# Spatial product of the second MLP in seven block products in place of eight

**Profiler page.** The page is one execution under the profiler, slowest core; times in us unless marked ns, Lnnn a source line. Parts: engine busy times, 40 slices in busy tenths (PEclk is TensorE's granted clock), DMA queues, the critical chain, the costliest instruction groups (busy, mean ns, idle before and its releaser), DMA issues.

```text
span 306.8 us, 7413 instructions
## 1 busy us (share of the span) xinstructions
PE 300.8 (98%) x2908; PEld 283.9 (93%) x2908; DVE 202.2 (66%) x353; ACT 158.8 (52%) x326; POOL 105.3 (34%) x101
## 2 busy tenths in 40 slices
PE   7999999999999999999999999999999999999996
PEld 2689899999999999999999988999999989999995
DVE  5989999996999879797271469917346365034332
ACT  7379986825775677267568937451213055212100
POOL 7450340127059035504501516722331068022410
PEclk9999999999999999999999999999999999999999
DMA  7999109001900720230070650000002200000012
GB/s 235 400 409 394 62 17 376 23 9 36 387 10 6 299 120 9 67 149 9 9 261 0 206 207 0 2 0 0 2 0 77 79 1 0 2 0 3 0 55 99
DMA packets 11321, 30.81 MB, mean 100 GB/s; under 512 B 1232, under 2 KB 6032, under 8 KB 10000
## 3 DMA queue, kind: packets, MB, share of 16 engines
q1 hardware_dynamic: 10864, 29.84, 26.3%
q10 hardware_dynamic: 416, 0.45, 0.5%
HBM read 27.43 MB, written 2.36 MB: 97 GB/s over the span
## 4 chain that ended last, share of the span: by engine, by line
PE 89%; DVE 7%; issue 1%; DMA 1%; ACT 1%; DVEq 0%; ACTq 0%
PE dense L975 34%; PE dense L415 5%; PE dense L416 5%; PE dense L417 5%; PE puy L415 3%; PE ps L416 3%; PE ps L415 3%; PE puy L416 3%; PE ps L417 3%; PE puy L417 3%; PE dense L1059 3%; PE ps L814 2%; PE puy L924 2%; DVE suffix L1619 2%; PE puy L900 2%; PE pkt L415 2%
## 5 line engine op out<-in xcount | busy, mean ns | idle before, releaser
L710 POOL TENSOR_TENSOR k_l<-sq,k_h 128x512 fp32r<-128x512 f32 x22 | 29.6, 1352 | 31.6 <-ACT sq L1364 29.1
L975 PE MATMUL dense<-xkr_h,wk_h 128*128 128x256 f32 x144 | 38.5, 289 | 0.0
L975 PE MATMUL dense<-xkr_h,wk_l 128*128 128x256 f32 x144 | 36.0, 283 | 0.0
L775 POOL TENSOR_TENSOR gated_l<-gf,gated_h 128x384 fp32r<-128x384 f32 x16 | 16.4, 1025 | 46.1 <-ACT gated_h L1518 36.2
L975 PE MATMUL dense<-k_h,wv_h 128*128 128x256 f32 x120 | 31.8, 291 | 0.0
L975 PE MATMUL dense<-k_h,wv_l 128*128 128x256 f32 x120 | 30.8, 282 | 0.0
L1518 ACT CAST gated_h<-gf 128x384 fp32r<-128x384 f32 x16 | 8.2, 513 | 42.9 <-DVE gf L1969 42.9
L975 PE MATMUL dense<-xkr_l,wk_h 128*128 128x256 f32 x144 | 30.4, 283 | 0.0
L975 PEld LDWEIGHTS dense<-xkr_h,wk_h 128*128 128x128 f32 x144 | 27.5, 191 | 0.3
L975 PEld LDWEIGHTS dense<-xkr_h,wk_l 128*128 128x128 f32 x144 | 26.7, 192 | 0.0
L1312 ACT ACTIVATE xf<-X,par 128x256 f32<-128x256 f32 x36 | 17.5, 504 | 15.1 <-DMA X<-y 14.7
(11 more groups left out here) (259 smaller groups left out, 904.8 us busy)
## 6 DMA issues: line engine op xcount, KB each, us to landing
inw<-in_units SPq DMA_DIRECT2D x6, 1154.5 KB, 6.9
vb<-in_vT SPq DMA_DIRECT2D x12, 384.0 KB, 8.1
inw<-in_units SPq DMA_DIRECT2D x4, 1026.5 KB, 9.4
wsg_raw<-in_wsgT SPq DMA_DIRECT2D x1, 2304.0 KB, 10.0
out_y<-y_out SPq DMA_DIRECT2D x12, 192.0 KB, 1.9
wk_raw<-in_moe_w_k SPq DMA_DIRECT2D x3, 512.0 KB, 10.2
wv_raw<-in_moe_w_v SPq DMA_DIRECT2D x4, 384.0 KB, 8.7
win_raw<-in_moe_w_in SPq DMA_DIRECT2D x3, 512.0 KB, 4.9
```

Source lines behind the costliest of these rows:

```text
L710: pool.tensor_tensor(k2_l[:, 2 * n:2 * n + 2], sq[:, j % 2].rearrange("p (g t) -> p g t", g=2), k2_h[:, 2 * n:2 * n + 2], ALU.subtract).th ...
L775: pool.tensor_tensor(gated_l[:, x, cols], gf[:, ng % 2], gated_h[:, x, cols], ALU.subtract).then_inc(gl_done, 1)
L975: return pe.matmul(pm[bk][:, n * T:(n + 1) * T], weight[:, t, cols], inputs[:, t], start=first, stop=last, skip_group_check=True)
```

**Timings so far.**

| what | measured |
|---|---|
| median of three runs | 308.17 us |
| profiled execution: time, span | 308.5 us, 306.8 us |
| TensorE busy | 300.8 us (98%) |
| VectorE, ScalarE, GpSimd busy | 202.2, 158.8, 105.3 us |
| granted clock of TensorE | 1.00 |
| chain that ended last | PE 89%, DVE 7% |
| from one gated tile to the next in the g stage | 3.12 us |
| from one gelu of v to the next (181.44, 183.48, 185.52) | 2.04 us |

**Task.**

```python
def _moe2_ref(x, w_in, g_ln, w_sg, b_sg, w_out):     # x: (2, 768, 384), w_in: (384, 1024)
    h = gelu(x @ w_in)                               # tanh form, written out in the reference
    u, v = (h[..., :d_ff // 2], h[..., d_ff // 2:])  # 512 columns each
    mu = np.mean(v, axis=-1, keepdims=True)
    var = np.mean((v - mu) ** 2, axis=-1, keepdims=True)
    v_n = (v - mu) / np.sqrt(var + 1e-06) * g_ln
    v_s = np.einsum('ts,bsd->btd', w_sg, v_n) + b_sg[None, :, None]   # w_sg: (768, 768)
    gated = u * v_s
    return (x + gated @ w_out)
```

**Patch.** The product of w_sg with the normalised v of both batch elements is taken as a two by two block product, in halves of w_sg by rows and columns and with the two batch elements as the other side's halves, and made by seven block products (the scheme of Strassen and Winograd). Four sums of blocks of w_sg (S1 to S4, 128x1152 each) are made by VectorE in the last stage of the first MLP, and seven blocks are split in place of the whole matrix. Four differences of v (T1 to T4, 128x384) are made for each of four groups of 128 columns, and seven parts of it are split (ScalarE high, VectorE low). The eight results of a group come out of PSUM on VectorE by additions along chains. For this the order becomes all tiles of v, all of u, four groups of seven products (9 matmuls each), all of o; x2 of the second batch element is split behind the first three tiles of v. x2 is stored to DRAM and loaded back, since its room holds parts meanwhile. w_in is loaded and split as two halves, the v half first, with w_sg between them.

```diff
+    PRODUCTS = (("A11", "B11"), ("S2", "T2"), ("S1", "T1"), ("A12", "B21"), ("S3", "T3"), ("S4", "B22"),
+                ("A22", "T4"))
+    PLACES = (0, 1, 2, 3, 1, 2, 1)
+    G_BANKS = 4
...
+        wiu_h, e = put("wiu_h", 0, [KT, DH], FR)
+        wiu_at = e
+        wiu_l, e = put("wiu_l", e, [KT, DH], FR)
+        wiu_raw, _ = put("wiu_raw", wiu_at, [KT, DH])
...
+        wsg_h, wsg_l, wsg_raw = {}, {}, {}
+        for name in ("A11", "A12", "A22", "S1", "S2", "S3", "S4"):
+            wsg_raw[name], _ = put(f"wsg_raw{name}", e, [THIRD, HALF])
+            wsg_l[name], e = put(f"wsg_l{name}", e, [THIRD, HALF], FR)
+        wsg_raw["A21"] = wsg_raw["S3"]
...
-        WSPLIT += [("win", win_raw, win_h, win_l, kt, kt + 1) for kt in range(KT)]
+        WSPLIT += [("wiv", wiv_raw, wiv_h, wiv_l, 0, KT), ("wiu", wiu_raw, wiu_h, wiu_l, 0, KT)]
         WSPLIT += [("wout", wout_raw, wout_h, wout_l, 0, GT)]
-        SOURCE = {"wk": w_k, "wr": w_r, "wv": w_v, "win": w_in, "wout": w_out}
+        SOURCE = {"wk": w_k, "wr": w_r, "wv": w_v, "wiv": w_in[:, DH:DFF], "wiu": w_in[:, 0:DH], "wout": w_out}
...
-        ORDER2 = []
-        for b, what in ((0, "vug"), (1, "x"), (0, "o"), (1, "vugo")):
-            for x in what:
-                if x == "x":
-                    ORDER2.append(("x", b, 0, 0))
-                if x == "v":
-                    ORDER2 += [("v", b, t, 0) for t in range(ST)]
-                if x in "ug":
-                    ORDER2 += [(x, b, f, h) for h in range(HALVES) for f in range(GT)]
-                if x == "o":
-                    ORDER2 += [("o", b, t, h) for h in range(HALVES) for t in range(KT)]
-        TILES2 = [t for t in ORDER2 if t[0] != "x"]
+        TILES2 = [("v", b, t, 0) for b in range(B) for t in range(ST)]
+        TILES2 += [("u", b, f, h) for b in range(B) for h in range(HALVES) for f in range(GT)]
+        BEFORE = len(TILES2)
+        TILES2 += [("o", b, t, h) for b in range(B) for h in range(HALVES) for t in range(KT)]
+
+
+        def g_bank(x, place_):
+            return (BEFORE + G_BANKS * (x % 2) + place_) % NR
+
+        def product_done(eng, x, q):
+            eng.wait_ge(g_mm, len(PRODUCTS) * x + q + 1)
+
+
+        READS = ((0, "p0"), (0, "p1"), (1, "p16"), (2, "p15"), (3, "C11"), (4, "C22"), (5, "C12"), (6, "C21"))
+        GATED = {"C11": (0, 0), "C22": (1, 1), "C12": (1, 0), "C21": (0, 1)}
...
+        SUMS = ("T1", "T2", "T3", "T4")
+        READ_BY = {"B11": "T1", "T2": "T4", "T1": "T2", "B21": "T4", "T3": "T3", "B22": "T3", "T4": "T4"}
...
+        def part_low(eng, x, q):
+
+            name = PRODUCTS[q][1]
+            summed(eng, x, READ_BY[name])
+            eng.wait_ge(parth_done, len(PRODUCTS) * x + q + 1)
+            eng.tensor_tensor(part_low_at(x, name), part_raw_at(x, name), part_h[x][:, q],
+                              ALU.subtract).then_inc(partl_done, 1)
...
+        WSG_SUMS = ("S1", "S3", "S2", "S4")
+        WSG_HIGHS = ("A11", "A22", "A12", "S1", "S3", "S2", "S4")
+
+        def wsg_low(eng, name):
+            eng.wait_ge(wsg_sums, len(WSG_SUMS))
+            eng.wait_ge(wsgh_done, WSG_HIGHS.index(name) + 1)
+            eng.tensor_tensor(wsg_l[name][:], wsg_raw[name][:], wsg_h[name][:], ALU.subtract).then_inc(wsgl_done, 1)
...
+            for j in parts_of("wiv"):
+                load_part(sp, j)
+            for name in ("A21", "A22", "A11", "A12"):
+                i, j = int(name[1]) - 1, int(name[2]) - 1
+                sp.dma_start(wsg_raw[name][:], wsgT.rearrange("(t p) s -> p t s", p=P)[
+                    :, j * THIRD:(j + 1) * THIRD, i * HALF:(i + 1) * HALF]).then_inc(s_wsg, 16)
+            for j in parts_of("wiu"):
                 load_part(sp, j)
             sp.dma_start(bsg[:], b_sg.partition_broadcast(P)).then_inc(s_bsg, 16)
-            last_k(sp, STAGES - 1)
-            sp.dma_start(wsg_raw[:], wsgT.rearrange("(t p) s -> p t s", p=P)).then_inc(s_wsg, 16)
-            last_v(sp, STAGES - 1)
+            for tile in VS:
+                emptied(sp, ("v", STAGES - 1, tile[1]))
+            sp.dma_start(x2_aside, x2[:].rearrange("p t n -> p (t n)")).then_inc(s_aside, 16)
+            product_done(sp, 0, len(PRODUCTS) - 1)
             load_part(sp, len(WSPLIT) - 1)
+            product_done(sp, 1, len(PRODUCTS) - 1)
+            sp.wait_ge(s_aside, 16)
+            sp.dma_start(x2[:].rearrange("p t n -> p (t n)"), x2_aside).then_inc(s_back, 16)
...
-            for n, (kind, b, x, y) in enumerate(TILES2):
+            def second_mlp(n, kind, b, x, y):
...
+            def spatial(x):
+
+                for q, (by, of) in enumerate(PRODUCTS):
+                    bk = g_bank(x, PLACES[q])
+                    again = PLACES[q] in PLACES[:q]
+                    if again:
+                        read(pe, x, {4: "p16", 5: "p15", 6: "C22"}[q])
+                    elif x < 2:
+                        pe.wait_ge(n_free[bk], len(range(bk, BEFORE, NR)))
+                    else:
+                        last_read(pe, x - 2, PLACES[q])
+                    part_there(pe, x, q)
+                    if (x, q) == (0, 0):
+                        pe.wait_ge(wsgh_done, len(WSG_HIGHS))
+                        pe.wait_ge(wsgl_done, len(WSG_HIGHS))
+                    low = part_low_at(x, of)
+                    three(pe, ring2[bk][:, 0:HALF], [((part_h[x][:, q, t], low[:, t]), (wsg_h[by][:, t], wsg_l[by][:, t]))
+                                                     for t in range(THIRD)], not again, True).then_inc(g_mm, 1)
+
+            for n in range(BEFORE):
+                second_mlp(n, *TILES2[n])
+            for x in range(GT):
+                spatial(x)
+            for n in range(BEFORE, len(TILES2)):
+                second_mlp(n, *TILES2[n])
...
+            def high_wsg(name):
+                if name == WSG_HIGHS[0]:
+                    last_k(act, STAGES - 1)
+                    act.wait_ge(wsg_sums, len(WSG_SUMS))
+                act.copy(wsg_h[name][:], wsg_raw[name][:]).then_inc(wsgh_done, 1)
...
-                    win = parts_of("win")
-                    high_weight(win[0])
+                    for j in parts_of("wiv"):
+                        high_weight(j)
                     key_high(s, 1)
-                    high_weight(win[1])
+                    split_x2(0)
                     key_high(s, 2)
+                    for j in parts_of("wiu"):
+                        high_weight(j)
                     key_high(s, 3)
-                    high_weight(win[2])
-                    split_x2(0)
+                    for name in WSG_HIGHS:
+                        high_wsg(name)
                     split_x2(1)
...
+
+            def high_part(x, q):
+                name = PRODUCTS[q][1]
+                summed(act, x, name if name in SUMS else SUMS[0])
+                act.copy(part_h[x][:, q], part_raw_at(x, name)).then_inc(parth_done, 1)
...
+            for n in range(B * ST):
+                filled2(act, "v", b, t, 0)
+                if n >= 3:
+                    act.wait_ge(vn_done, n - 2)
+                act.activation(gv[:, n % 3], ring2[n % NR][:, 0:DH], ACT.Gelu_apprx_tanh).then_inc(n_free[n % NR], 1)
+                if n < KT:
+                    split_x2(2, n)
+            parts = [(x, q) for x in range(GT - 1) for q in range(len(PRODUCTS))]
+            for n in range(B * HALVES * GT):
+                b, y, x = n // (HALVES * GT), n // GT % HALVES, n % GT
+                gate_in(b, x, y)
+                if n:
+                    at = 2 * (n - 1) if n <= 7 else n + 6
+                    for x_, q in parts[at:at + (2 if n <= 7 else 1)]:
+                        high_part(x_, q)
+            for x in range(GT):
+                for name in GATED:
+                    gated_high(x, name)
+                    if x == 0 and name in ("C11", "C12"):
+                        for q in range(4) if name == "C11" else range(4, 7):
+                            high_part(GT - 1, q)
+                if x == 1:
+                    high_weight(len(WSPLIT) - 1)
...
+            def sum_wsg(name):
+
+                n = WSG_SUMS.index(name)
+                dve.wait_ge(s_wsg, 64)
+                if n >= 2:
+                    dve.wait_ge(wsg_sums, 3 if name == "S4" else 1)
+                a, c, op = {"S1": ("A21", "A22", ALU.add), "S2": ("S1", "A11", ALU.subtract),
+                            "S3": ("A11", "A21", ALU.subtract), "S4": ("A12", "S2", ALU.subtract)}[name]
+                dve.tensor_tensor(wsg_raw[name][:], wsg_raw[a][:], wsg_raw[c][:], op).then_inc(wsg_sums, 1)
...
-                    for j in parts_of("win"):
+                    for name in WSG_SUMS:
+                        sum_wsg(name)
+                    for j in parts_of("wiv"):
                         low_part(dve, j, wl2_done)
                     split_x2(0)
+                    for j in parts_of("wiu"):
+                        low_part(dve, j, wl2_done)
+                    for name in WSG_HIGHS[:4]:
```

(296 more changed lines are left out.)

97 lines of the change are left out of this document (6 added, 91 removed).

**Estimate beforehand.** TensorE was taken to bound the kernel where the change acts; -6.2 us of matmuls + 2.3 + 2.9 us of waits = -1.0 us. Expected 306.8 us, between 302.5 and 311.0; faster by over 0.2% 0.58, within 0.2% 0.14, slower 0.28.

**After the run.** The edit cost 0.97% of the run time.

The kernel got slower: 311.02 us (median of four runs, 310.90 to 311.61) against 308.17 us, a ratio of 1.0097 with a 95% interval of 1.0084 to 1.0110. The profiled execution took 310.98 us with a span of 309.3 us, 2.5 us more than before.

The account below looks back on a forecast made before the run.

Parts of the forecast that it names:

- 36 matmuls fewer: Products of w_sg on TensorE: 252 matmuls in place of 288, at 0.173 us each, 6.2 us less.
- The wait for k_h: End of the first MLP: ScalarE's last k_h ends near 175.8 us, TensorE wants it at about 173.4, waits some 2.3 us.
- VectorE's work in the products just fits: Groups of products: VectorE's work of 7.3 to 11.5 us a group just fits TensorE's 10.9 us.
- the second wait: Tiles of v: second batch element's split ends near 196.7 us, TensorE wants it at about 193.8; 2.9 us in the sum.
- the four sums of its blocks fit into 7.09 us of idle time: VectorE before its first win_l: 7.09 us idle should hold the four w_sg sums if loads land by 164 us.
- The prediction's own way to a slower kernel: Loads of w_sg land some 5 us later, delaying all VectorE's chain; about 311 us; slower in all given 0.28.
- either wait could shrink: Remark on the sum of -1.0 us: the wait for k_h or that for the second batch element's split may shrink.

**Why the prediction was wrong.**

**The main cause.** The change makes TensorE wait, at the first tile of v of the second batch element, for a split of that element's x2 that VectorE does too late. The tile came 4.5 us late, and its nine matmuls took 1.7 us more at a lower clock. VectorE was late because the lows of w_sg (the low parts of its seven blocks, some 1.3 us each) stood ahead of that split in its program. With the lows moved behind it (and three casts of ScalarE that they need), the kernel took 305.29 us in place of 311.02; with ScalarE's order mended as well it took 303.07, which is 5.0 us less than the kernel before.

**What was right.** The prediction said that TensorE bounds the kernel, that 36 matmuls fewer save 6.2 us, and that two waits come against it, one for the last k_h (the high part of the first MLP's last k group, from ScalarE) and one for the split of the second batch element's x2. All three are in the trace. The products take 44.0 us in the changed kernel (237.08 to 281.08), 5.9 us less than 288 matmuls at 0.173 us. The wait for k_h was put at 2.3 us; 2.0 us is listed, and the first tile of v starts 2.12 us later (181.28, before 179.16). ScalarE's timeline of the changed kernel shows how: the last k_h, behind the cast of wiu, ends at 175.29, where it had been put near 175.8.

```profile
172.67 1.46 ACT L1378 CAST wiu_h<-wiu_raw 128x1536 fp32r<-128x1536 f32 x1
...
174.66 0.63 ACT L1475 ACTIVATE k_h<-relu 128x512 fp32r<-128x512 f32 x1
```

That VectorE's work in the products just fits was right as well: no wait of TensorE is listed there.

**Where it went wrong: the second wait.** The wait for the split of the second batch element was put at 2.9 us, and its size was wrong twice over. Worked out from TensorE's starts, the measured sum is +2.12 (first wait) + 4.52 (second) + 1.69 (slower matmuls) - 5.9 = +2.4 us, where the forecast was -6.2 + 2.3 + 2.9 = -1.0; the last matmul of all stands at 305.96 us, before at 303.45, so +2.5.

First, VectorE's chain was longer than estimated. The prediction let the loads of w_sg land by 164 us and the four sums of its blocks fit into 7.09 us of idle time, which ended at 167.14. That did not come out even as put, since four sums of some 1.4 us from 164 end near 169.6. The first sum began at 165.59, when the loads had landed, and the four ended at 173.15. VectorE's timeline of the changed kernel (start, length, instruction, and in brackets the idle time before it):

```profile
165.59 1.36 DVE L1948 TENSOR_TENSOR wsg_rawS<-wsg_rawS,wsg_rawA 128x1152 f32<-128x1152 f32 x1 [5.83 <-DMA wsg_rawA<-in_wsgT]
166.87 2.45 DVE L1948 TENSOR_TENSOR wsg_rawS<-wsg_rawA,wsg_rawS 128x1152 f32<-128x1152 f32 x1
169.24 2.44 DVE L1948 TENSOR_TENSOR wsg_rawS<-wsg_rawS,wsg_rawA 128x1152 f32<-128x1152 f32 x1
171.79 1.36 DVE L1948 TENSOR_TENSOR wsg_rawS<-wsg_rawA,wsg_rawS 128x1152 f32<-128x1152 f32 x1
173.06 2.83 DVE L515 TENSOR_TENSOR wiv_l<-wiv_raw,wiv_h 128x1536 fp32r<-128x1536 f32 x1
...
187.53 3.89 DVE L594 TENSOR_TENSOR wsg_lS<-wsg_rawS,wsg_hS 128x1152 fp32r<-128x1152 f32 x3
191.33 0.69 DVE L2118 BATCH_NORM_STATS2 stats<-gv 128x6 f32<-128x512 f32 x1
...
197.00 0.95 DVE L1954 TENSOR_TENSOR x_l<-x,x_h 128x768 fp32r<-128x768 f32 x1
```

Two of the sums took 2.45 us in place of 1.36, 1.09 us more each, and they are the two that had an op of GpSimd, a low of k, under way when they began (GpSimd's timeline):

```profile
165.96 2.14 POOL L823 TENSOR_TENSOR k_l<-sq,k_h 128x512 fp32r<-128x512 f32 x1 [14.54 <-ACT sq L1487]
169.15 1.31 POOL L823 TENSOR_TENSOR k_l<-sq,k_h 128x512 fp32r<-128x512 f32 x1 [1.06 <-ACT sq L1487]
```

The Trainium skill, "SBUF — State Buffer", section "Who interferes with whom", says that a VectorE instruction with two SBUF inputs contends with a GpSimd instruction that reads SBUF; these rows agree. The low of wiv (2.83 us, that of wiu, of the same size, 1.74) and the first split of x2 (3.39 us, before 2.28) met an op of GpSimd too, and are longer by 1.1 us each. In the kernel with both orders mended GpSimd's ops lie elsewhere, and the long ones move with them: the fourth sum, with one of them under way, took 2.27 us, and the first split of x2, behind the last of them, 2.28.

```profile
172.05 2.27 DVE L1950 TENSOR_TENSOR wsg_rawS<-wsg_rawA,wsg_rawS 128x1152 f32<-128x1152 f32 x1
...
177.01 2.28 DVE L1956 TENSOR_TENSOR x_l<-x,x_h 128x640 fp32r<-128x640 f32 x3
```

```profile
171.24 4.24 POOL L823 TENSOR_TENSOR k_l<-sq,k_h 128x512 fp32r<-128x512 f32 x2 [0.51 <-ACT sq L1487]
```

From the first sum on VectorE has next to no idle time up to the statistics, which began at 191.33 where 189.6 was expected; the split ended at 197.95 in place of 196.7, and TensorE wanted it at 193.57 in place of 193.8. The four lengthened ops make up 4.4 us of this chain. How much of the wait would be left without them is open, as no run takes GpSimd's ops out of their way.

The prediction's own way to a slower kernel, loads of w_sg 5 us later and a time of about 311 us, is not what happened: the loads were 1.6 us later than put, and that the figure lies near the measured time is chance.

Second, the prediction priced a wait by its length alone. Behind this one TensorE's matmuls of 512 columns stand 0.43 us apart in place of 0.227, and the granted clock between 199 and 201 us is 0.50 (1.2 GHz in place of 2.4). With the idle time filled by matmuls the tile ran at 0.23 us a matmul, and the kernel took 310.03 us in place of 311.02. The Trainium skill, "TensorE: Matmul & The Clock Gate", section "Wait — 56ns, not 53.3ns?", says that a matmul of 512 columns starts every 426.7 ns at the lower clock; the 0.43 us here agree.

**The sum itself.** The second wait was worked out for a TensorE that the first had already made 2.3 us late, so adding the two was right: together they are the lateness of the second half of v. What misled was the remark that either wait could shrink, as if that would shorten the time. With the k_h order put back and nothing else changed, the first wait was gone and the time was 311.07 us all the same, since the second grew from 4.4 to 6.2 us: the chain of VectorE ended at the same time (the split at 197.81 us in place of 197.95), and its end alone set when the second half of v could begin. The terms that turned the forecast are the second wait, 1.6 us longer than put, and the slower matmuls behind it, 1.7 us that were not in the sum.

**What to carry to other kernels.**

Saving matmuls pays only if the engine that does the sums and splits in their place finishes before TensorE asks; go along that engine's program in order, and put what is needed late (here the lows of w_sg, done at 191 us and first read at 237) behind what is needed soon. Where a wait of the bounding engine hangs on a chain that another engine runs through without idle time, reckon from the end of that chain: to mend a wait that lies ahead of it gives nothing back. Look what GpSimd does beside VectorE's large ops before you price them by size: here that made 2.45 us of 1.36. A wait of TensorE costs more than its length if its clock falls.

**What was not expected of the hardware.**

The clock also fell behind the shorter wait, that of 2.0 us for k_h, in at least one run. In the profiled run with the lows moved, where that wait is the only long one of these stages, the window from 175 to 180 us shows a granted clock of 0.66:

```profile
175.00:180.00 5.00, 4.45 (x24) 4.45 (x25) 5.00 (x5) 4.97 (x6) 1.28 (x1) 0.66 0.01 3
```

That kernel's four runs took 304.61 and 304.71 us with a granted clock of 1.00 over the span, and 305.88 and 306.37 us with 0.994, so the fall was worth some 1.5 us. In the profiled run of the change the same wait, equally long, left the clock at 1.00 there: sixteen matmuls of k_l behind it took 2.17 us, and 3.52 us in the profiled run with the lows moved. Why it fell in one and not in the other is not shown.
